# Turning x into rows: the three turns of the second token block moved from the batch's end into the next batch's first block, each behind a product of the other PSUM bank

### What is the reference?

```python
# B, H, S, D = 4, 8, 576, 64; d_model 512, d_ff 2048; E = 8 experts of width 1024
scores = q @ k.T / 8;  keep the 32 largest of a row;  attn = softmax;  x = attn @ v      # 2304 x 512
h = x @ w_in;  g = where(h > 0, h, exp(min(h, 0)) - 1);  x2 = g @ w_out                  # 2304 x 512
xn = x2 / (norm(x2) + 1e-6);  logits = xn @ en.T / tau;  expert = argmax(logits)
out[tokens of e] = gate * (relu(x2 @ w1[e]) @ w2[e])
```

### What does the change do?

The turns of the first block stand behind H1 and H3 of the second block. The turns of the second block stand behind H1, H3 and H5 of the first block of the next batch. H1, H3 and H5 use bank 1. Batch 0 has then only 2 turns beside its H products, the batches 1, 2 and 3 have 3 and 2, and the last three turns of all stay in `last_turn`. The batch has 36 steps and nothing is left over. The counts that the waits need (`uses`, `freed`) are lowered in batch 0, where the turns of a second block do not exist.

```diff
-            BESIDE = (1, 5)
+            BEHIND = ((1, 3), (1, 3, 5))
...
-                    extra = [("rows", 0, BESIDE.index(i), 0, 1)] if blk and i in BESIDE else []
-                    positions.append(extra + [("hidden", blk, i, 0, 1)])
+                    extra = [("rows", 1 - blk, BEHIND[1 - blk].index(i), 0, 1)] if i in BEHIND[1 - blk] else []
+                    positions.append([("hidden", blk, i, 0, 1)] + extra)
...
-            positions += [[("rows", 1, i, 0, 1)] for i in range(len(ROWS[1]))]
...
+        FIRST_ROWS = [at for at, ops in enumerate(MLP_POSITIONS) for op in ops if op[:2] == ("rows", 1)]
+        def left_out(mb, at):
+            return RPL if mb else sum(at > first for first in FIRST_ROWS)
+        def uses(mb, bank_, n, at):
+            return BANK_USES[bank_] * mb + n - (left_out(mb, at) if bank_ == 0 else 0)
+        def freed(mb, bank_, n, at):
+            return ACT_USES[bank_] * mb + n - (left_out(mb, at) if bank_ == 0 else 0)
...
             def mlp(mb, m, pos):
                 for kind, blk, i, part, parts, n, (by_act, chunk) in mlp_at(m, pos):
+                    if (kind, blk, mb) == ("rows", 1, 0):
+                        continue
-                        wait(pe, mlp_free[bank_], ACT_USES[bank_] * mb + by_act)
+                        wait(pe, mlp_free[bank_], freed(mb, bank_, by_act, 2 * m + pos))
...
-                        tile = row_tile(mb, blk, i)
-                        tok = S * mb + blk * NB[0] + off
+                        tile = row_tile(mb - blk, blk, i)
+                        tok = S * (mb - blk) + blk * NB[0] + off
```

More of the change, by code:

```diff
@@ L313, in mlp_schedule @@
                     if kind == "rows":
-                        numbered[-1].append((kind, blk, i, by_act[1], 0, used[0], free))
+                        numbered[-1].append((kind, blk, i, 0 if blk else by_act[1], 0, used[0], free))
                     else:
@@ L320, in mlp_schedule @@
                         by_act[bank_] += kind != "hidden"
-                        chunk[bank_] = FC * blk + i + 1 if kind == "hidden" else 0
+                        if kind != "rows":
+                            chunk[bank_] = FC * blk + i + 1 if kind == "hidden" else 0
             return numbered, used, by_act
@@ L333, in attention_moe_program @@
         EARLY = max(at for at, ops in enumerate(MLP_POSITIONS) for op in ops if op[0] == "hidden") // 2 + 1
-        EARLY_SUMS = [op[6][0] + 1 for ops in MLP_POSITIONS for op in ops if op[0] == "rows"][len(ROWS[0]) - 1]
-        ROWS_STEP = min(m for m in range(MLP_STEPS) if MLP_POSITIONS[2 * m][0][:2] == ("rows", 1))
-        LAST_DOWN = [ACT_USES[op[2] % 2] * (B - 1) + op[6][0] + 1 for ops in MLP_POSITIONS for op in ops
+        EARLY_SUMS = [op[6][0] + 1 for ops in MLP_POSITIONS for op in ops if op[:2] == ("rows", 0)][-1]
+        LAST_DOWN = [freed(B - 1, op[2] % 2, op[6][0] + 1, len(MLP_POSITIONS)) for ops in MLP_POSITIONS for op in ops
                      if op[:2] == ("down", 1) and op[3] == 0]
@@ L443, in _ @@
             for par in range(2):
-                sp.wait_ge(mlp_done[par], BANK_USES[par] * (B - 1) + LAST_HIDDEN[1][par])
+                sp.wait_ge(mlp_done[par], uses(B - 1, par, LAST_HIDDEN[1][par], len(MLP_POSITIONS)))
             for par in range(2):
@@ L870, in place_gates @@
                 mm.then_inc(gates_placed, 1)
-            for m in range(LEFT, ROWS_STEP):
+            for m in range(LEFT, MLP_STEPS):
                 mlp(B - 1, m, 0)
@@ L988, in x_high @@
                     for par in range(2):
-                        wait(act, mlp_done[par], BANK_USES[par] * (b - 1) + LAST_HIDDEN[blk][par])
+                        wait(act, mlp_done[par], uses(b - 1, par, LAST_HIDDEN[blk][par], len(MLP_POSITIONS)))
                 act.copy(x_h[blk][:, j * n:(j + 1) * n], x_f[:, 0:n]).then_inc(xh_done, 1)
@@ L1000, in mlp @@
                     bank_ = 0 if kind == "rows" else i % 2
-                    N = BANK_USES[bank_] * mb + (n + 1)
+                    if (kind, blk, mb) == ("rows", 1, 0):
+                        continue
+                    N = uses(mb, bank_, n + 1, 2 * m + pos)
                     if kind == "hidden":
@@ L1080, in norms @@
                 if k == 0:
-                    act.wait_ge(mlp_free[0], ACT_USES[0] * (B - 1) + EARLY_SUMS)
+                    act.wait_ge(mlp_free[0], freed(B - 1, 0, EARLY_SUMS, len(MLP_POSITIONS)))
                 else:
```

### Where does the old version spend its time?

One profiled execution on the slowest core, in us unless ns is written; L12 is line 12 of the kernel. 1 busy time (PEld: TensorE's weight loads), 2 busy tenths in 40 slices (PEclk: granted clock), 3 DMA queues, 4 the chain that ended last, 5 costly groups with the idle time before them and its releaser, 6 DMA issues. The chain is left out here.

```text
span 1263.7 us, 23900 instructions
## 1 busy us (share of the span) xinstructions
PE 1154.0 (91%) x7271; PEld 917.1 (73%) x7271; DVE 916.0 (72%) x3405; ACT 735.1 (58%) x1720; POOL 563.1 (45%) x768
## 2 busy tenths in 40 slices
PE   4566799999999998999999999998999999999997
PEld 2344587778677777867877786787787788888886
DVE  4989999979759997975999797599128566346351
ACT  4567686667457666754776675576354266336341
POOL 3787756645536664553666555355100011211111
PEclk9867899999989998998999899899999999999999
DMA  7310011200001120000111000000006155344411
GB/s 226 99 39 12 6 24 25 47 23 6 7 27 24 25 47 23 7 6 26 25 24 38 26 13 6 27 1 2 9 23 261 38 182 206 140 169 172 172 36 39
DMA packets 80356, 73.00 MB, mean 58 GB/s; under 512 B 60454, under 2 KB 60454, under 8 KB 79728
## 3 DMA queue, kind: packets, MB, share of 16 engines
q1 hardware_dynamic: 74096, 56.13, 14.2%
q0 software_dynamic: 3520, 10.75, 2.5%
q10 hardware_dynamic: 2624, 4.72, 1.1%
HBM read 62.14 MB, written 10.22 MB: 57 GB/s over the span
## 5 line engine op out<-in xcount | busy, mean ns | idle before, releaser
L531 POOL TENSOR_TENSOR probs<-scores,probs 128x576 f32<-128x576 f32 x144 | 203.8, 1415 | 248.4 <-ACT probs L957 248.1
L709 PE MATMUL mlp<-g,wout 128*128 128x320 f32 (+1 forms) x1024 | 276.8, 412 | 0.0
L1211 DVE MAX8 top<-larger_of 128x8 f32<-128x288 f32 x576 | 246.0, 448 | 1.4
L709 PEld LDWEIGHTS mlp<-g,wout 128*128 128x128 f32 x1024 | 186.4, 191 | 61.8 <-issue 18.6
L1220 DVE MATCH_REPLACE8 larger_of<-top,larger_of 128x288 f32<-128x288 f32 x432 | 189.1, 443 | 0.0
L700 PE MATMUL mlp<-x_h,win_h 128*128 128x256 f32 (+1 forms) x512 | 166.6, 325 | 11.3 <-DVE g L1327 10.9
L700 PE MATMUL mlp<-x_l,win_h 128*128 128x256 f32 (+1 forms) x512 | 155.2, 303 | 0.0
L700 PE MATMUL mlp<-x_h,win_l 128*128 128x256 f32 (+1 forms) x512 | 155.0, 303 | 0.0
L950 ACT COPY scores<-sc 128x288 f32<-128x288 f32 x288 | 103.7, 406 | 85.6 <-PE sc L647 68.5
L489 POOL TENSOR_TENSOR smaller_of<-scores 128x288 int32<-128x288 int32 x144 | 115.1, 799 | 79.0 <-ACT scores L950 50.7
L1327 DVE SCALAR_TENSOR_TENSOR g<-g,mlp 128x256 f32<-128x256 f32 (+1 forms) x128 | 57.4, 449 | 104.9 <-ACT g L1011 104.6
(11 more groups left out here) (232 smaller groups left out, 2127.7 us busy)
## 6 DMA issues: line engine op xcount, KB each, us to landing
w_exp<-in_moe_w SPq DMA_DIRECT2D x16, 2048.0 KB, 14.0
raw_q<-in_q SPq DMA_DIRECT2D x64, 64.0 KB, 2.1
raw_k<-in_k SPq DMA_DIRECT2D x32, 128.0 KB, 2.3
vals<-in_v SPq DMA_DIRECT2D x32, 128.0 KB, 2.4
g<-in_moe_w_in SPq DMA_DIRECT2D x4, 1024.0 KB, 5.5
wout<-in_moe_w_out SPq DMA_DIRECT2D x1, 4096.0 KB, 14.1
x_rows<-g ACTq DMA_DIRECT2D x12, 256.0 KB, 2.0
x_rows<-g ACTq DMA_DIRECT2D x8, 192.0 KB, 2.1
```

The lines of the kernel that those rows point to most:

```text
L531: pool.tensor_tensor(pr, scores[:, T % NSC, :], pr, ALU.subtract).then_inc(mask_done, 1)
L709: mm = pe.matmul(mlp_ps[bank_][:, 0:NB[blk]], wout[:, c, i * P:(i + 1) * P], g[:, c * NB[blk]:(c + 1) * NB[blk]], start=(c == 0), stop=(c ...
L1211: ins = dve.max(ranks(T, half, 8 * r, 8 * r + 8), folds(T, half))
```

### What were the times without the change?

| what | value |
|---|---|
| time, median of 3 runs | 1266.42 us |
| the profiled execution | 1265.41 us, its span 1263.7 us |
| PE busy (matmul) | 1154.0 us, 91% |
| DVE, ACT, POOL busy | 916.0 us (72%), 735.1 us (58%), 563.1 us (45%) |
| mean granted TensorE clock | 0.956 of full |
| steps with both attention and MLP | from 146 us to about 907 us |

### Faster or slower?

The kernel now needs 2.5% less time.

The changed kernel took 1233.4 us (median of 4; 1232.98 to 1236.13), the kernel before 1265.56 on the same occasion: a ratio of 0.975, 95% interval 0.9733 to 0.9766. The gain is 32 us; I had forecast 22 and a range that ended at 1237. The direction and the places were right, the size was not.

The account below looks back on a forecast made before the run. PE was taken as the bound, losing time to waits and low clock at row turns. Terms 15.9 + 3.0 + 1.7 + 1.4 = 22.0 us off 1265.41 gave 1243.4, or 1244.4 as median; range 1237 to 1256.

Parts of the forecast that it names:

- What bounds the kernel: Whole kernel: PE, busy 1154 of 1263.7 us, loses time at row turns through waits (18.5 us) and low clock.
- First block, 15.9 us: First block of batches 1 to 3, nine turns moved: 5.3 us gained per batch, 15.9 in all.
- free sum of 6.5: First turn to H6 in batch 1: 20.0 us without waits and at full clock, 6.5 less than before.
- the 13.40 "as it is": H1 to H6 in batch 1's first block: taken unchanged at 13.40 us from the old rows.
- Second block, first turn, 3.0: Second block, batches 0 to 2: 1.5 us gained in batches 1 and 2, nothing in batch 0, 3.0 in all.
- second turn, 1.7: Second block, batches 0 to 2: behind H3 instead of H4 it has no wait, 3 × 0.57 = 1.7 us gained.
- Last batch, 1.4: Last batch, second block, two turns: 0.7 us gained at each, 1.4 in all.
- At nothing: Rows' DMAs, first batch's skipped turns, SP's weight waits and what stands behind the batches: no cost or gain.
- The clock that falls in the new waits: Rival, both blocks: short new waits keep PE at the low clock, gain only 14.2 us, 1252.2 us; chance 0.22.
- The clock that never falls: Rival, everywhere: clock stays at 2.4 GHz, second block's first turn gives more, gain 27.0 us, 1239.4 us; chance 0.15.
- DVE takes it back: Rival, first block's down part: DVE paces it and the 15.9 us go, 1260.3 us; chance 0.09.
- ACT as the bound: Rival, all 17 turns: ACT's lateness costs PE 2.7 us each, 46 us, giving 1272 us; chance 0.04.

Follow-up runs that it names:

- e7: Kernel before, with one tile of 36 in each of batches 1 to 3 ranked over 16 columns instead of 288: 1255.88 us, ratio 0.9931.
- e8: Changed kernel, with one tile of 36 in each of batches 1 to 3 ranked over 16 columns instead of 288: 1230.62 us, ratio 0.9735.
- e3: Kernel before, with 17 and 5 idle transposes on PE ahead of the boundary's second and third turn: 1260.81 us, ratio 0.996.
- e2: Kernel before, with only the first block's turns moved, behind H1 and H3 of the second block: 1256.16 us, ratio 0.9922.
- e5: Changed kernel, with the first block's turns behind H3 and H7 of the second block instead of H1 and H3: 1231.56 us, ratio 0.9736.
- e1: Kernel before, with only the second block's turns moved, behind H1, H3 and H5 of the next batch's first block: 1241.97 us, ratio 0.9805.

### Why was the prediction wrong?

**What bounds the kernel** was right: PE, and at the turns the wait and the clock.

**First block, 15.9 us: the step that failed, 23.8 measured.** I took 1.2 us of new waits a batch off a free sum of 6.5, and nothing behind H6. Both were wrong. In batch 1 the time up to H6 fell by 26.52 − 20.01 = 6.51, as if no wait were new. Of the new waits only one came, 0.86 us, and against it H4 lost its 0.66: that wait I had counted twice, as new ahead of the turn, and again in the 13.40 "as it is". Bank 0 was never late for the square, and ACT carried the turns at no cost that can be seen. That the sum without new waits came so close is partly luck, since it held an old wait and lacked a new one of nearly the same size. Behind H6 came 1.24 us more. I had called 6.5 the bound, and it was none: I took what follows H6 as fixed, though DVE set its pace there (4.07 us late before, 1.66 in the changed kernel). e7 and e8 show that this lateness costs the 1.24. The window of the boundary showed DVE busy 0.51 of 10.2 us, and I used it as an argument that DVE has room; a batch's H part had less of it than I took. The batches 2 and 3 gained 7.9 and 8.2 where batch 1 gained 7.75. So the 7.9 us by which this term was short are 3.6 of new waits, 3.7 behind H6, and 0.6 from the batches 2 and 3.

**Of a boundary's 7.75 us** the clock is 2.65 by e3, the lateness behind H6 1.24 by e7 and e8, and the rest, 3.9, is by subtraction what the new places hide of waits and turns.

**Second block, first turn, 3.0, and second turn, 1.7: 7.3 measured together.** The waits were sized well (0.8 and 1.6 against 0.65 and 1.25), and the fall of the clock came for 3.4 us, as I had it, in two of three batches. Batches 0 and 1 gained 0.8 and 2.5, near my 0.57 and 2.07. Batch 2, where it didn't fall, gained 4.0, near what I had worked out for that case (3.1 + 0.57). That the 7.3 lie above 4.7 is thus the chance of one execution in part, by the traces of the old placement that took less; e2's median, 9.8 with the last batch, says that this part is not large.

**Last batch, 1.4: 1.6 measured.** **At nothing:** what lies outside these stretches is 0.7 us longer in all, and from the first down part of the last block to the end it takes 319.2 us before and 319.0 after. So the DMAs, SP's waits and the end cost next to nothing, as said.

**The rivals.** The clock that falls in the new waits: only in the second block, where it had fallen before too. At the first block, with one wait of 0.86 us, it fell at none of 21 boundaries in seven traces, and 1252 is contradicted. The Trainium skill (TensorE: Matmul & The Clock Gate, section "A second HAM failure mode: psum-queue depth-cycling") lets the clock swing where TensorE idles a little, and often, between groups of matmuls. The traces agree where two waits stand around one turn (7 falls in 12) and not at the first block. The clock that never falls came nearest to the result, and was still 6 us short: it lacked the 3.7 behind H6 and kept the new waits. Against the falling clock I had the last batch, where 1.60 us lowered nothing; that was less of a sign than it looked, since in e7 it fell after one of these waits. DVE takes it back: the opposite was so. ACT as the bound: nothing of it (its 1272 also leaves out the 1.0 us that the other sums add for the median).

**The range** was too narrow at its low end because its best case was built from the same rows as the forecast and inherited their error.

### What carries over to other kernels?

Before work of one engine is moved into another stretch, ask which engine is behind there. If it is another one, the moved work may cost less than its own time, because the waits for the late engine shrink (here 1.24 us a batch, far behind the place of the change), and the rows of that stretch are no measure of how it runs afterwards. Count a wait once: one that is in the rows taken "as they are" is not new. And a wait taken away from one consumer of a late engine is met by the next one (e5: 0.3 us for 1.6).

### What did the runs show of the hardware?

With fillers on PE the granted clock was 1.00 through 10 us in which it was at 0.50 without them, worth 2.65 us, but likely not in every run: e3's seven runs differ by 10 us and their mean clocks by 0.009.

Whether PE's clock comes down after a wait differs between executions of the same code, and between equal places of one. After 0.4 or 0.65 us ahead of a row turn and 1.25 behind it, it fell for 3.4 us at 7 of 12 places. After 2.3 to 2.6 us ahead of a row turn in the second block (kernel before, e1, e3, e7) it fell at 10 of 12. After the wait of 2.13 at the boundary (kernel before, e2, e7) it fell at 9 of 9. After one wait of 1.60 in the last batch it fell at 1 of 8, in e7:

```profile
901.97 0.63 PE L719 MATMUL mlp<-ident,x_t 128*128 128x128 f32 x4 [1.60 <-issue]
903.10:906.50 3.40, 3.40 (x15) 3.40 (x15) 0.00 (x0) 0.77 (x4) 0.00 (x0) 0.50 0.20 77
```

And in the down part of the last batch's first block PE waits 2.6 us for DVE in all 13 traces, whatever the placement of the turns; the clock fell behind it in 4 of them, the changed kernel's among them:

```profile
849.04 0.80 PE L692 MATMUL pv_ps<-probs_t,vals 128*64 128x64 f32 x20 [2.61 <-DVE x_f L1280]
850.10:853.50 3.40, 3.40 (x12) 2.75 (x12) 3.39 (x17) 0.94 (x2) 1.41 (x1) 0.50 0.00 0
```

So a trace in which the clock holds after a wait does not show that such a wait is harmless.
